# A long convolution and two expert layers: whole-height products in the row transform, split gate products, and a regrouped turn of the second expert stage

**Profiler page.** How to read it: one execution, slowest core, us unless ns; L and a number is a source line. 1 busy time by engine, 2 the same in 40 slices (tenths; PEclk the granted TensorE clock), 3 DMA queues, 4 the chain that set the end, 5 groups by cost and what they waited for, 6 DMA issues and landing times.

```text
span 1873.9 us, 39630 instructions
## 1 busy us (share of the span) xinstructions
PE 1812.3 (97%) x11682; PEld 1424.2 (76%) x11682; DVE 1456.9 (78%) x3289; ACT 1083.3 (58%) x2269; POOL 918.9 (49%) x885
## 2 busy tenths in 40 slices
PE   8999999999989789999999999997999999999998
PEld 5666666667658768888888888876788888888886
DVE  6558999999996777777777777776677777777776
ACT  2553333333324457777777777765666666666665
POOL 2446545545552037777777777774333333333333
PEclk9999999999989889999999999998999999999999
DMA  2003444445755621111111111226211121121221
GB/s 95 2 10 92 111 126 121 123 120 147 190 117 127 116 74 46 47 47 48 48 46 48 48 48 46 50 61 107 68 43 42 45 65 45 45 87 45 85 64 59
DMA packets 233477, 138.46 MB, mean 74 GB/s; under 512 B 142072, under 2 KB 221170, under 8 KB 233250
## 3 DMA queue, kind: packets, MB, share of 16 engines
q1 hardware_dynamic: 211490, 97.49, 21.0%
q0 software_dynamic: 21888, 39.70, 7.5%
HBM read 96.15 MB, written 43.09 MB: 74 GB/s over the span
## 4 chain that ended last, share of the span: by engine, by line
PE 68%; DVE 22%; issue 5%; DMA 1%; POOL 1%; ACT 1%; SPq 0%; POOLq 0%; ACTq 0%; DVEq 0%
PE ps L1576 18%; PE ps L1580 18%; PE ps L1577 17%; DVE POOLED L600 7%; DVE ps L609 4%; PE ps L434 3%; PE ps L419 3%; PE ps L1750 2%; DVE POOLED L645 2%; DVE POOLED L616 2%; DVE POOLED L635 2%; DVE POOLED L633 2%; PE ps L1202 2%; PE ps L2284 1%; PE ps L2262 1%
## 5 line engine op out<-in xcount | busy, mean ns | idle before, releaser
L2498 POOL DMA_INDIRECT out<-moe_o,moe_idx x192 | 188.1, 980 | 382.7 <-DVE moe_o L2423 329.4
L2413 DVE SCALAR_TENSOR_TENSOR moe_h_lo<-ps,moe_h_hi 128x512 fp32r<-128x512 f32 x384 | 259.7, 688 | 120.2 <-ACT moe_h_hi L2347 113.5
L1576 PE MATMUL ps<-moe_x_hi,moe_w_hi 128*128 128x512 f32 x760 | 306.7, 404 | 3.4 <-DVE moe_w_lo L2386 1.6
L1576 PE MATMUL ps<-moe_h_hi,moe_w_hi 128*128 128x512 f32 x760 | 305.0, 401 | 0.0
L1580 PE MATMUL ps<-moe_h_lo,moe_w_hi 128*128 128x512 f32 x760 | 297.9, 392 | 0.7 <-DVE moe_h_lo L1954 0.4
L1580 PE MATMUL ps<-moe_x_lo,moe_w_hi 128*128 128x512 f32 x760 | 298.1, 392 | 0.0
L1577 PE MATMUL ps<-moe_x_hi,moe_w_lo 128*128 128x512 f32 x760 | 296.9, 391 | 0.0
L1577 PE MATMUL ps<-moe_h_hi,moe_w_lo 128*128 128x512 f32 x760 | 296.5, 390 | 0.0
L2347 ACT ACTIVATE moe_h_hi<-ps 128x512 fp32r<-128x512 f32 x384 | 229.9, 599 | 107.7 <-PE ps L1580 99.4
L1954 DVE SCALAR_TENSOR_TENSOR moe_h_lo<-ps,moe_h_hi 128x512 fp32r<-128x512 f32 x376 | 256.7, 689 | 34.6 <-ACT moe_h_hi L1838 28.5
L1838 ACT ACTIVATE moe_h_hi<-ps 128x512 fp32r<-128x512 f32 x376 | 225.7, 604 | 82.8 <-PE ps L1580 68.0
(11 more groups left out here) (254 smaller groups left out, 3391.4 us busy)
## 6 DMA issues: line engine op xcount, KB each, us to landing
moe_x<-rows SPq DMA_DIRECT2D x49, 260.0 KB, 2.8
X<-in_x SPq DMA_DIRECT2D x64, 192.5 KB, 4.4
V<-in_v SPq DMA_DIRECT2D x64, 192.5 KB, 3.9
XF<-in_xf SPq DMA_DIRECT2D x64, 192.5 KB, 2.5
moe_w_raw<-in_moe_w SPq DMA_DIRECT2D x24, 512.0 KB, 4.0
SPEC<-attention SPq DMA_DIRECT2D x23, 512.0 KB, 7.6
attention<-POOLED SPq DMA_DIRECT2D x48, 220.0 KB
rows<-moe_out,moe_r_idx POOLq DMA_INDIRECT x196
```

What stands on the lines that cost most here:

```text
L1576: nc.tensor.matmul(o, hi, m_hi, start=start, stop=False)
L2413: nc.vector.scalar_tensor_tensor(out=h_lo[c][:], in0=ph[c % 4][:], scalar=0.0, in1=h_hi[c][:].bitcast(F32), op0=ALU.max, op1=ALU.subtract) ...
L2498: pool.indirect_dma_start(dst, bass.IndirectOffsetOnAxis(ap=idx[:, a:a + 1].bitcast(U32), axis=0), o[:, a, :], None, bounds_check=last_row ...
```

**Timings so far.**

| what | before |
| --- | --- |
| time of the profiled execution | 1875.7 us |
| its span in the trace | 1873.9 us |
| TensorE products, busy | 1812.3 us, 97% |
| VectorE busy | 1456.9 us, 78% |
| ScalarE busy | 1083.3 us, 58% |
| GpSimd busy | 918.9 us, 49% |
| granted TensorE clock, mean | 0.982 |
| stretch 330 to 500 us (transform): TensorE / VectorE / ScalarE busy | 170.00 / 168.21 / 61.66 of 170 us |
| stretch 500 to 680 us (end of transform, routing): TensorE / VectorE busy, clock | 150.24 / 146.31 of 180 us, 0.88 |
| stretch 1400 to 1860 us (second expert stage): TensorE / VectorE busy | 460.00 / 358.12 of 460 us |
| one data unit of the transform, from one `icols` (421.37) to the next (427.74) | 6.37 us |
| one tile of the second expert stage, from behind one `send_back` (1500.17) to the next (1512.03) | 11.86 us |

**Computes.**

```python
# convolution along the sequence, S = 11456, B = 2, D = 128
h_filt = (np.maximum(pos_emb @ w1, 0.0) @ w2) * window
y = irfft(rfft(x * v, n=2*S, axis=1) * rfft(h_filt, n=2*S, axis=0), n=2*S, axis=1)[:, :S]
x = (x * y).reshape(B * S, D)                    # 22912 rows of 128

# expert layer 1 (8 experts, D = 128, F = 1024)
logits = x @ w_gate + modality_bias[modality_id]
e_idx = argmax(logits); gate_w = softmax(logits)[e_idx]
out[mask] = gate_w * (relu(x[mask] @ w1[e]) @ w2[e])   # for each expert e

# expert layer 2: the same with logits = normed(x) @ normed(expert_emb).T / tau
```

**Patch.** In the transform, `rows` makes one product of 119 output columns where there were two of 64 and 55; since the second strip used a table with its halves exchanged, the copy behind it is now three ScalarE operations, two of which exchange the halves of the odd part. `irows` makes its odd product first and signals each product by itself; the copy of the odd part waits for that one alone. VectorE's operations of a unit stand in another order. In the first routing stage, each gate product of 128 output columns and 104 moving columns becomes two of 64 and 64, one for each strip. In the second expert stage, the turn of the next rows stands right behind `send_back`, and VectorE takes the row numbers of the next tile earlier. Declarations of the smaller table and of one semaphore are left out below.

```diff
@@ -54,7 +54,7 @@
 PITCH = 160
 TMAX = (N + NE * (T - 1)) // T
 NHI = TA * (TMAX + 2)
-NWG = 104
+NWG = 64
 LANES = 2
 ROUND = 1.5 * 2.0 ** 23
 
@@ -80,7 +80,7 @@
     time, real = slots()
     f = np.arange(H1)
     a = 2.0 * np.pi * ((np.arange(N1)[:, None] * f[None, :]) % N1) / N1
-    dft_rows = np.concatenate([np.cos(a), -np.sin(a), np.cos(a)], 1)
+    dft_rows = np.concatenate([np.cos(a), -np.sin(a)], 1)
     p = 2.0 * np.pi * ((np.arange(H2)[:, None] * np.arange(N2)[None, :]) % N2) / N2
     gap = np.zeros((ODD - H2, N2))
     dft_cols = np.concatenate([np.concatenate([np.cos(p), gap, np.sin(p)], 0),
@@ -415,11 +416,8 @@
             p = rows_ps(g)
             for a in range(2):
                 for c in range(G):
-                    f = slice(c * 2 * H1, (c + 1) * 2 * H1)
-                    nc.tensor.matmul(p[0:ODD, a, f], W[g % 2][0:N1, a, c, 0:ODD], dft_rows[0:N1, 0:2 * H1],
-                                     start=True, stop=True)
-                    mm = nc.tensor.matmul(p[ODD:KW, a, f], W[g % 2][0:N1, a, c, ODD:KW], dft_rows[0:N1, H1:3 * H1],
-                                          start=True, stop=True)
+                    mm = nc.tensor.matmul(p[0:KW, a, c * 2 * H1:(c + 1) * 2 * H1], W[g % 2][0:N1, a, c, 0:KW],
+                                          dft_rows[0:N1, :], start=True, stop=True)
             mm.then_inc(rows_mm, 1)
 
         def cols(g):
@@ -455,11 +453,10 @@
                 pe.wait_ge(q_ready, t)
             else:
                 pe.wait_ge(spec_ready, NU)
-            for x in range(2):
+            for x, done in ((1, irows_odd), (0, irows_mm)):
                 z = Z[t % 2][0:2 * H1, :, x * H2:(x + 1) * H2, :].rearrange("p a i c -> p a (i c)")
-                mm = nc.tensor.matmul(ps[3][0:N1, x, 0:W4], idft_rows[0:2 * H1, x * N1:(x + 1) * N1], z,
-                                      start=True, stop=True)
-            mm.then_inc(irows_mm, 1)
+                nc.tensor.matmul(ps[3][0:N1, x, 0:W4], idft_rows[0:2 * H1, x * N1:(x + 1) * N1], z,
+                                 start=True, stop=True).then_inc(done, 1)
 
         pe.wait_ge(tables_in, 16 * 5)
         rows(0)
@@ -488,8 +485,12 @@
             act.wait_ge(rows_mm, g + 1)
             if g >= 2:
                 act.wait_ge(cols_mm, g - 1)
-            nc.scalar.activation(A[g % 2][0:KW].rearrange("p a c x f -> p a (c x f)"),
-                                 rows_ps(g)[0:KW, :, 0:F4], ACT.Copy).then_inc(a_ready, 1)
+            p = rows_ps(g)[:, :, 0:F4]
+            q = p.rearrange("p a (c x f) -> p a c x f", c=G, x=2)
+            nc.scalar.activation(A[g % 2][0:ODD].rearrange("p a c x f -> p a (c x f)"), p[0:ODD], ACT.Copy)
+            for x in range(2):
+                cp = nc.scalar.activation(A[g % 2][ODD:KW, :, :, x, :], q[ODD:KW, :, :, 1 - x, :], ACT.Copy)
+            cp.then_inc(a_ready, 1)
 
         def keep_spectrum(g):
 
@@ -498,7 +499,7 @@
 
         def after_irows(t):
 
-            act.wait_ge(irows_mm, t + 1)
+            act.wait_ge(irows_odd, t + 1)
             if t >= 2:
                 act.wait_ge(r_ready, t - 1)
             nc.scalar.activation(OD[t % 2], ps[3][0:N1, 1, 0:W4], ACT.Copy).then_inc(odd_ready, 1)
@@ -605,6 +606,7 @@
         def unfold(t):
 
             dve.wait_ge(odd_ready, t + 1)
+            dve.wait_ge(irows_mm, t + 1)
             for m, op in ((1, ALU.subtract), (0, ALU.add)):
                 last = nc.vector.tensor_tensor(out=ps[3][0:N1, m, 0:W4], in0=ps[3][0:N1, 0, 0:W4],
                                                in1=OD[t % 2], op=op)
@@ -623,17 +625,16 @@
             dve.wait_ge(q_signed, t + 1)
             nc.vector.tensor_tensor(out=Q[t % 2], in0=R[:, :, 0], in1=Q[t % 2], op=ALU.add).then_inc(q_ready, 1)
 
-        def spectrum(t):
-
-            dve.wait_ge(prod_done, 2 * t + 2)
-            if t >= 2:
-                dve.wait_ge(icols_mm, t - 1)
+        def spectrum(t, r):
+
+            if r == 0:
+                dve.wait_ge(prod_done, 2 * t + 2)
+                if t >= 2:
+                    dve.wait_ge(icols_mm, t - 1)
             y = Y[t % 2].rearrange("p a c r f -> p (a c) r f")
             p = PR.rearrange("p h x (s f) -> p h x s f", f=H1)
-            nc.vector.tensor_tensor(out=y[:, :, 0, :], in0=p[:, 0, 0], in1=p[:, 1, 1], op=ALU.subtract
-                                    ).then_inc(yr_done, 1)
-            nc.vector.tensor_tensor(out=y[:, :, 1, :], in0=p[:, 0, 1], in1=p[:, 1, 0], op=ALU.add
-                                    ).then_inc(y_ready, 1)
+            nc.vector.tensor_tensor(out=y[:, :, r, :], in0=p[:, 0, r], in1=p[:, 1, 1 - r],
+                                    op=(ALU.subtract, ALU.add)[r]).then_inc((yr_done, y_ready)[r], 1)
 
         def finish(t):
 
@@ -654,13 +655,18 @@
         for t in range(NT + 2):
             if t < NT:
                 times(t, 0)
+            if t >= 2:
+                unfold(t - 2)
+            if t < NT:
                 times(t, 1)
             if t >= 2:
-                unfold(t - 2)
                 turn_sign(t - 2)
+            if t < NT:
+                spectrum(t, 0)
+            if t >= 2:
                 add_halves(t - 2)
             if t < NT:
-                spectrum(t)
+                spectrum(t, 1)
             if t + AHEAD < NT:
                 fold_odd(t + AHEAD)
             if t >= 2:
@@ -1199,8 +1205,10 @@
                     pe.wait_ge(z_done, j - len(psl) + 1)
                 for a in range(4):
                     at = (h * 4 + a - GROUPS[j][0]) * NE
-                    mm = nc.tensor.matmul(psl[j % len(psl)][:, at:at + NWG], xT[h % PB][:, a * 128:(a + 1) * 128],
-                                          wg[:], start=True, stop=True)
+                    for r in range(2):
+                        mm = nc.tensor.matmul(psl[j % len(psl)][r * 64:(r + 1) * 64, at:at + NWG],
+                                              xT[h % PB][:, a * 128 + r * 64:a * 128 + (r + 1) * 64],
+                                              wg[:], start=True, stop=True)
                 mm.then_inc(lg_done, 1)
 
         def ranks(j):
@@ -2300,9 +2308,12 @@
                 pe.sem_inc(back_done, 1)
             else:
                 send_back(g)
+            at = HC - 1 if opens else HC - 3 if reads else 3
+            if at == 3:
+                turn(g + 2)
             pe.wait_ge(w_ready, start * 2 + 2)
             for c in range(3, HC):
-                if c == HC - 1:
+                if c == at and c > 3:
                     turn(g + 2)
                 up(g, q, c)
                 down(g, q, c - 3)
@@ -2405,6 +2416,7 @@
         def numbers_on(n):
 
             dve.wait_ge(x_in, n * 16)
+            dve.wait_ge(xt_done, n + 1)
             nc.vector.tensor_copy(meta_a[:], x[:, :, D:ROW]).then_inc(x_free, 1)
 
         def hidden(g, c):
@@ -2429,7 +2441,6 @@
             dve.wait_ge(x_free, g + 1)
             ch.step(nc.vector.tensor_copy(meta_b[:], meta_a[:]))
             ch.settle()
-            numbers_on(g + 2)
 
         dve.wait_ge(w_hi_begun, 1)
         subtract(0, slice(0, half_w)).then_inc(w_begun, 1)
@@ -2457,6 +2468,7 @@
         hidden(0, 7)
         turn(2)
         carry(0, Chain(dve, chain))
+        numbers_on(2)
         write_plan(nc, first.chain, k, plan, True, first.planned)
         dve.wait_ge(first.planned, 1)
         ends = []
@@ -2464,21 +2476,25 @@
             hidden(1, c)
             if c == 1:
                 rows(1)
+                carry(1, Chain(dve, chain, 1))
+            if c == HC - 2:
+                numbers_on(3)
             ends.append(limit(dve, plan, c))
         ends.append(limit(dve, plan, NE))
         turn(3)
-        carry(1, Chain(dve, chain, 1))
 
         def body(g, q, s, start):
             for c in range(HC):
                 hidden(g, c)
                 if c == 1:
                     rows(g)
+                    carry(g, Chain(dve, chain, g))
+                if c == 3:
+                    numbers_on(g + 2)
                 if 4 <= c <= 6:
                     split_half(q, g, (c - 4) // 2, (c - 4) % 2)
             turn(g + 2)
             split_half(q, g, 1, 1)
-            carry(g, Chain(dve, chain, g))
 
         sections(dve, ends, None, body)
         g = ends[NE]
```

More of the change, by code:

```diff
@@ L212, in sem @@
         return ctx.enter_context(nc.semaphore(name))
-    dft_rows = sb("dft_rows_sb", [NP, 3 * H1])
+    dft_rows = sb("dft_rows_sb", [NP, 2 * H1])
     dft_cols = sb("dft_cols_sb", [128, 2 * N2])
@@ L281, in attention @@
     z_ready = sem("z_ready")
+    irows_odd = sem("irows_odd")
     irows_mm = sem("irows_mm")
```

**Outcome.** The edit cost 0.62% of the run time.

The changed kernel took 1885.57 us (median of 5 runs, 1883.93 to 1889.37); the kernel before took 1875.1 us beside it. The ratio is 1.0062, with a 95% interval of 1.0047 to 1.0077: it is slower, by 10.5 us. The profiled execution took 1889.37 us, the slowest of the five; its span is 1887.5 us.

What follows compares the result with a forecast made beforehand. The prediction took TensorE to bound the kernel where the change acts, in the transform together with VectorE. Transform 5, second expert stage 8 and routing 5 us came off: 1875 - 5 - 8 - 5 = 1857 us, range 1841 to 1871.

Steps and rivals of the forecast that it cites:

- the rows are in well before the earlier turn: Second expert stage: the next tile's rows were expected to have landed before the turn moved behind send_back; no wait was counted.
- The transform: Data units of 6.37 us: VectorE's new order frees about 0.2 us, TensorE then sets the pace; 0.08 us from 64 units, 5 us.
- VectorE's waits on itself: Transform: add_halves starts 0.65 us after the operation it waits for, against some 0.53 us without a wait; reordering frees about 0.2 us.
- both engines bound it: Transform: TensorE and VectorE are both busy without a gap, a data unit taking 6.37 us.
- The filter units: Transform: the 32 filter units stay about the same; ScalarE's three copies take some 2.0 us, just inside the unit.
- The turn of the next rows: Second expert stage: one break less on TensorE saves 0.18 us in each of some 46 tiles, 8 us.
- The gate products: Routing: some 37 us of the chain, a third might go, but ScalarE and VectorE are close behind; 5 us.
- The strongest way to the other side: Transform: later times holds back cols, earlier unfold waits for irows; 0.4 us more per data unit, 1888 us; slower: 0.08.

**Why the prediction was wrong.**

The forecast was 1857 us, within 1841 to 1871, and faster with a chance of 0.85; the kernel came out at 1885.57 us, slower. The main cause is one sentence on the second expert stage, that the rows are in well before the earlier turn. They are not, at each of the seven changes of expert. The row load stands in the sync queue's program behind a wait for the last split of the weights and behind two weight loads, and arrived, at the change that was read in detail, at 1494.1 us where TensorE wanted it at 1490.0. The tile there took 5.7 us more than an ordinary one: 3.9 us are the wait and the rest are mostly products that start 0.43 us apart instead of 0.23, while the granted clock averaged 0.72 of 2.4 GHz over 6 us. The seven changes cost 37.6 us in that trace, 24.3 us of them waits. With only this load issued ahead of the weights, the kernel took 1858.0 us; with the second stage as it was before, 1855.7 us; and the second stage's change alone in the kernel before took 1907.4 us. So the second stage's part costs 30 to 33 us, where 8 us of gain were forecast.

What hid it: the profile before shows no wait for these rows in that stage, since they arrived before they were wanted, and the one tile that was read for the forecast, 1500 to 1512 us, ends with a change of expert: the weight loads at 1509.76 and 1510.21, the rows at 1511.26. The turn behind `send_back` would have stood at 1512.0 there, 0.8 us after the issue of its rows. The Trainium skill's page "DMA: Bandwidth & Descriptors" says in its section "Queues, rings and completion order" that on each engine the descriptors of a queue are consumed in ring order; this case fits it: behind the weight loads the rows arrived 3.98 us after their load was issued, ahead of them 2.99 us after it. No run here shows the order inside an engine by itself. With the row load ahead of the weight loads, but still behind the wait for the split weights, the kernel took 1869.6 us, 15.9 us less.

The other terms, against what was measured:

- The transform. The forecast took 0.08 us from each of 64 data units, 5 us, since TensorE would then set the pace at 6.22 to 6.36 us. It set it at 6.12 us: 0.25 us from each, 16 us. The term was mis-sized because the strips' cost was looked for in their own stretch, 1.63 us against 1.67 us whole, and not around it: with them gone `icols` ahead went from 1.61 to 1.52 us and `cols` behind from 1.59 to 1.45 us. With the strips kept and VectorE's order new, `cols` took 1.54 us and `irows` 1.48 instead of 1.54 us: so 0.11 us of the 0.25 come from VectorE's order and 0.14 from the strips. The Trainium skill's page "TensorEngine Tiling (Array Packing)", section "Key Properties", says that a change of the tiling mode drains TensorE; the traces fit it, in that the first strip pair took 0.15 us where the others took 0.09 and the products on both sides were slower.
- The reason given for the transform's gain, VectorE's waits on itself, was right. That both engines bound it was nearly so: VectorE set the 6.37 us, and TensorE with its strips needed 6.26 us. Whole products alone gave 1874.3 us, no change against the 1874.6 us beside it; VectorE's order alone gave 1871.3 us, TensorE setting the pace at 6.26 us, inside the forecast's 6.22 to 6.36; only together they take off the 0.25 us.
- The filter units were to stay the same. They went from 3.26 to 3.11 us, also by the missing strips, since with whole products alone they do the same; the first `irows` behind them came 2.4 us earlier. ScalarE's three copies fit in, as forecast.
- The turn of the next rows, joined to the turning back of the result (`send_back`), was to save 0.18 us a tile, 8 us. It saves 0.07 us, 3 us: the second four turns do not take 0.25 us but 0.36, and `send_back` ahead of them 0.43. In the stage as a whole the saving showed only when the rows came early for every expert: 561.8 us from the first `send_back` to the end, against 565.0 us with the turns apart.
- The gate products were to give 5 us. Alone they gave 5.4 us (1869.2 against 1874.6 us); in the changed kernel the routing is 3.4 us shorter.
- The strongest way to the other side was looked for in the transform, a later `cols` and an earlier `unfold` that wait. Neither wait came.

The gains outside the second stage together were 20.5 us by the kernel with that stage undone (1855.7 against 1876.2 us beside it), for the 10 us forecast. In the version that loads the rows early for every expert, the kernel took 1852.1 us, 5 us from the forecast. That this is so near is partly luck, since the transform was taken too low by more than 10 us and the joined block too high by 5. But what turned a gain into a loss is the one wait.

**What to carry to other kernels.**

Before an operation is moved earlier, ask when its input is there in the worst tile, not in the ordinary one. Follow the load back to its issue, and read what stands ahead of it in the issuing engine's program: here a wait and a megabyte of weights, at every change of section only. An input without a wait in the profile may have had little slack: here the turn moved 5.6 us earlier in a tile (1517.6 to 1512.0 by the trace of before) and then waited 3.5 us on average, so the slack was about 2 us, by this estimate. Then the load has to move with its user; doing both gave 1852 us where one gave 1886.

Where two engines are both full in a loop, expect little from cutting one: here the cuts alone brought the end of the transform 3.3 and 4.8 us forward, both together 19.7 us. A busy share near 100% doesn't tell which of the two sets the pace; relieving one engine alone and looking at the time of a unit does.

**What the runs showed of the hardware.**

- In the changed kernel, a wait of 3.9 us on TensorE, which had been busy without a gap before it, was followed by a stretch at the lower clock: from 1495.14 to 1498.13 us products of 512 columns started 0.43 us apart, then again 0.23 us. Six of its seven waits of 3.1 to 3.9 us were followed by such a stretch (mean granted clock 0.50 to 0.75 in the 6 us behind), the one of 3.27 us ending at 1793.7 us was not (1.00). In the kernel with the row load just ahead of the weight loads, the clock stayed at 1.00 behind six waits of 1.2 to 1.6 us and was 0.72 behind the one of 3.9 us.
- Four transposes of 128 columns right behind four others take 0.36 us more, and the first four then 0.43 us instead of 0.35: joining the two blocks saved 0.07 us only.
- A VectorE operation that waits for the one just ahead of it starts 0.65 us behind it, against 0.53 us for one that waits for nothing near (107 partitions, 440 elements). With another operation put in between, the step is 0.52 us. The Trainium skill's page "VectorE: DVE Perf Modes", section "The DRAIN you can't avoid", says that a semaphore behind each of a row of copies costs nothing extra. That does not carry over to this loop: here the wait on the operation just ahead costs 0.12 us, and the measurement decides.
- A block of products in column strips (64 and 55 columns) between blocks of whole products slowed its neighbours: the 16 records of `icols` ahead of it took 1.61 us and 1.52 us without strips behind them, and a filter unit of `rows` and `cols` took 3.26 us with strips and 3.11 us without.
